# Lighter masks, narrower low halves of the queries, another order of VectorE's steps, and a new start, in attention followed by two feed-forward layers

## What was changed

Bias masks are written by one select on GpSimd that reads only the bias, where an addition read bias and mask. The low halves of the queries of a second unit are made of 320 columns where it was 384, and its tail queries are laid out ahead of the others for odd heads. The negative mean moves from VectorE to GpSimd, and the squares are of (sum - 1024 x), so that ScalarE waits for the SoLU alone. On GpSimd the split of x stands ahead of the split of the values. On VectorE one of the two copies of projections stands behind the score subtractions and the row maximum of h, and normalisation ahead of the weight split, the inversion and the additions. The full scan of s is made before the first item, and not after item 0. The idle matmuls at the start are 34 on zeros, and no longer wait for the identity. Token tiles 2 and 12 start at items 25 and 95 (26 and 97 before), and the parts of the hidden product and of the projection, and the items at which w_out is split, are cut otherwise.

```diff
--- before.py
+++ after.py
@@ -85,11 +85,11 @@
 NPJ = NC * (NT // 2)
 
 
-H_PARTS = ((0, 9, 9), (9, 14, 16), (16, 20, 24))
-PJ_PARTS = ((0, 5, 13), (13, 24, 24), (0, 13, 24))
+H_PARTS = ((0, 9, 9), (9, 13, 16), (16, 17, 24))
+PJ_PARTS = ((0, 5, 14), (14, 24, 24), (0, 13, 24))
 
 TOKEN_TILES = (0, 1, 9, 10, 2, 3, 4, 5, 6, 7, 8, 11, 12, 13, 14, 15, 16, 17)
-STARTS = [13, 19, 26, 34, 41, 49, 57, 63, 71, 77, 83, 89, 97, 103, 110, 116, 122, 128, 134]
+STARTS = [13, 19, 25, 34, 41, 49, 57, 63, 71, 77, 83, 89, 95, 103, 110, 116, 122, 128, 134]
 STEPS = 6
 END = STARTS[NT]
 STEP_AT = {}
@@ -108,7 +108,7 @@
 W_IN_FROM = 10
 W_OUT_LOAD = 10
 QK_LOAD = 5
-W_OUT_AT = [12, 15, 16, 18, 20, 21, 26, 28]
+W_OUT_AT = [13, 14, 16, 18, 20, 22, 24, 28]
 EARLY_FROM = 123
 
 
@@ -169,6 +169,13 @@
 
 def scales_slot(u):
     return BASE[u + 1] + 2
+
+
+def query_at(tile, e):
+
+    if tile == NQ - 1:
+        return 0 if e else CUT
+    return (tile - 2 + e) * P
 
 
 def buffer_of(load):
@@ -743,7 +750,7 @@
                 p = buffer_of(load)
                 pool.wait_ge(*behind)
                 pool.wait_ge(qk_hi_done, load + 1)
-                q_rows = (slice(DH, P), slice(0, QW[c]))
+                q_rows = (slice(DH, P), slice(0, CUT) if FIRST_KIND[u] else slice(e * TAIL, e * TAIL + CUT + TAIL))
                 k_cols = slice(QW[c], QW[c] + KN[c])
                 pool.tensor_tensor(qk_hi[p][q_rows], qk_raw[p][q_rows], qk_hi[p][q_rows].bitcast(F32),
                                    ALU.subtract).then_inc(q_lo_done, 1)
@@ -783,8 +790,10 @@
 
             def variance(t):
                 p = t % 2
+                pool.wait_ge(solu_done, t + 1)
+                pool.tensor_scalar(neg_mu[:, p:p + 1], solu_sum[:, p:p + 1], -1.0 / F1, None, ALU.mult).then_inc(mu_done, 1)
                 pool.wait_ge(sq_done, t + 1)
-                pool.tensor_scalar(var_eps[:, :], sq_sum[:, p:p + 1], 1.0 / F1, 1e-6, ALU.mult, ALU.add).then_inc(var_done, 1)
+                pool.tensor_scalar(var_eps[:, :], sq_sum[:, p:p + 1], 1.0 / F1 ** 3, 1e-6, ALU.mult, ALU.add).then_inc(var_done, 1)
                 pool.wait_ge(var_done, t + 1)
                 pool.tensor_tensor(rstd[:, p:p + 1], var_eps[:, :], minus_half[:, :], ALU.pow).then_inc(rstd_done, 1)
                 return rstd_done, t + 1
@@ -812,7 +821,8 @@
                 else:
                     blocks = bias[e][0][:, :].rearrange("p (j c) -> p j c", c=P)
                     masked, plain_ = blocks[:, 2:5:2, :], blocks[:, 3:5, :]
-                pool.tensor_tensor(masked, plain_, mask[:, :].unsqueeze(1).broadcast_to([P, 2, P]), ALU.add).then_inc(bias_masked, 1)
+                pool.affine_select(out=masked, in_=plain_, compare_op=ALU.is_ge, fill=MASKED, base=0,
+                                   pattern=[[0, 2], [-1, P]], channel_multiplier=1).then_inc(bias_masked, 1)
                 return bias_masked, load_of(u, e) + 1
 
             def mask_bias_tail(u):
@@ -832,10 +842,10 @@
                     behind = split_qk(u, e, behind)
                 for u, e in MASK_AT.get(n, ()):
                     behind = mask_bias_tail(u) if e is None else mask_bias(u, e)
+                if n in SPLIT_X_AT:
+                    behind = split_x(SPLIT_X_AT[n])
                 for u, e in VALUES_AT.get(n, ()):
                     behind = split_v(u, e)
-                if n in SPLIT_X_AT:
-                    behind = split_x(SPLIT_X_AT[n])
                 if r == 5:
                     behind = variance(t)
                 for i in range(W_IN_POOL):
@@ -891,6 +901,8 @@
                                          start=False, stop=True)
                         continue
                     p = buffer_of(load_of(u, part if e is None else e))
+                    if not c:
+                        q_at = query_at(tile, part if e is None else e)
                     q = qk_hi[p][:, q_at:q_at + P]
                     for lo_, hi_ in [(0, w)] if w <= BANK else [(0, w // 2), (w // 2, w)]:
                         ps = psum[:, at + lo_:at + hi_]
@@ -1075,10 +1087,11 @@
                         last = pe.matmul(bank(4 + k), gl, w2_hi[f][:, NC * P:], start=False, stop=(f == NF2 - 1))
                     last.then_inc(out_last, 1)
 
+            pe.wait_ge(zeros_done, 1)
+            unread = plain_mask[:, 0:P // 2].bitcast(BF16)
+            for _ in range(34):
+                pe.matmul(bank(H_BANK + 1, P), unread, unread, start=True, stop=True)
             pe.wait_ge(consts_done, 4)
-
-            for _ in range(20):
-                pe.matmul(bank(H_BANK + 1, P), ident_bf[:, :], ident_bf[:, :], start=True, stop=True)
             pe.wait_ge(heads_done, 1)
             for n in range(-2, END):
                 t, r = STEP_AT.get(n, (None, None))
@@ -1139,12 +1152,8 @@
             dve.wait_ge(cum_hi_done, 1)
             dve.tensor_tensor(cum_parts[NH:DH, :], cum_first[:, :], cum_parts[0:NH, :].bitcast(F32),
                               ALU.subtract).then_inc(cum_parts_done, 1)
-
-            def sum_all():
-
-                dve.tensor_tensor_scan(cum[:, :], s_pos[:, :], s_pos[:, :], 0.0, ALU.add, ALU.bypass).then_inc(cum_done, 1)
-
-                dve.memset(prob[:, PROB_AT[2] + SEQ:PROB_AT[2] + NQ * P], 0.0).then_inc(zeros_done, 1)
+            dve.tensor_tensor_scan(cum[:, :], s_pos[:, :], s_pos[:, :], 0.0, ALU.add, ALU.bypass).then_inc(cum_done, 1)
+            dve.memset(prob[:, PROB_AT[2] + SEQ:PROB_AT[2] + NQ * P], 0.0).then_inc(zeros_done, 1)
 
             def row_max(n, tile, e, col):
                 u, k = ITEM[n]
@@ -1257,11 +1266,10 @@
                 dve.scalar_tensor_tensor(out=es[:, :], in0=h_of(t), scalar=rden1[:, 0:1], in1=es[:, :],
                                          op0=ALU.mult, op1=ALU.mult,
                                          accum_out=solu_sum[:, p:p + 1]).then_inc(solu_done, 1)
-                dve.wait_ge(solu_done, t + 1)
-                dve.tensor_scalar(neg_mu[:, p:p + 1], solu_sum[:, p:p + 1], -1.0 / F1, None, ALU.mult).then_inc(mu_done, 1)
 
             def norm(t):
                 p = t % 2
+                dve.wait_ge(mu_done, t + 1)
                 dve.wait_ge(rstd_done, t + 1)
                 dve.tensor_scalar(es[:, :], es[:, :], neg_mu[:, p:p + 1], rstd[:, p:p + 1],
                                   ALU.add, ALU.mult).then_inc(ln_done, 1)
@@ -1287,35 +1295,33 @@
 
             for n in range(-2, END + 1):
                 t, r = STEP_AT.get(n, (None, None))
-                if r == 0 and t >= 3:
-                    copy_x2(2 * (t - 3) + 1)
                 if 0 <= n + 1 < ITEMS:
                     for tile, e, col in TILES[n + 1]:
                         row_max(n + 1, tile, e, col)
                 if r == 3:
                     max1(t)
+                if r == 0 and t >= 3:
+                    copy_x2(2 * (t - 3) + 1)
                 if r == 5:
                     solu(t)
                 if 0 <= n < PLAIN_ITEMS:
                     copy_plain(n)
-                    if n == 0:
-                        sum_all()
                 elif 0 <= n < ITEMS:
                     split_probs(n)
                 if n in SCALES_AT:
                     scale_pair(SCALES_AT[n])
                 if r == 4 and t >= 2:
                     copy_x2(2 * (t - 2))
+                if r == 0 and t >= 1:
+                    norm(t - 1)
                 if 0 <= n - W_IN_FROM - 1 < W_IN_PARTS - W_IN_POOL:
                     split_w_in(W_IN_POOL + n - W_IN_FROM - 1)
+                for u in range(UNITS):
+                    if BASE[u + 1] == n:
+                        invert(u)
                 for u, e in SUMS_AT.get(n, ()):
                     if u >= PLAIN:
                         add_parts(u, e)
-                for u in range(UNITS):
-                    if BASE[u + 1] == n:
-                        invert(u)
-                if r == 0 and t >= 1:
-                    norm(t - 1)
                 if r in (1, 2) and t >= 1:
                     split_ln(t - 1, r - 1)
                 if n in X_AT:
@@ -1437,8 +1443,8 @@
 
             def square(t):
                 p = t % 2
-                sc.wait_ge(mu_done, t + 1)
-                sc.activation(squares[:, :], es[:, :], ACT.Square, bias=neg_mu[:, p:p + 1],
+                sc.wait_ge(solu_done, t + 1)
+                sc.activation(squares[:, :], es[:, :], ACT.Square, scale=-float(F1), bias=solu_sum[:, p:p + 1],
                               accum_out=sq_sum[:, p:p + 1]).then_inc(sq_done, 1)
 
             def copy_ln(t, part):
@@ -1554,7 +1560,8 @@
         plain[:, e, :, 2] = kT[[h + e for h in plain_heads], :, :CUT]
 
     first = np.concatenate([qT[:, :, :CUT], kT[:, :, :CUT]], axis=2)
-    second = np.concatenate([qT[:, :, CUT:cut], tails, kT], axis=2)
+    second = np.stack([np.concatenate([tails[h], qT[h, :, CUT:cut], kT[h]] if h % 2 else
+                                      [qT[h, :, CUT:cut], tails[h], kT[h]], axis=1) for h in range(NH)])
 
     def twice(x):
```

## The program it belongs to

```python
def _attn_ref(q, k, v, s):                       # 4 batches, 8 heads, 576 tokens, head size 64
    scores = (1 / sqrt(64)) * np.matmul(q, k.transpose(0, 1, 3, 2))
    causal = np.triu(np.ones((S, S), dtype=bool), k=1)
    cum = np.cumsum(np.maximum(s, 0.0), axis=-1)
    bias = -(cum[:, :, :, None] - cum[:, :, None, :])
    scores = np.where(causal, -1e9, scores + np.minimum(bias, 0.0))
    attn = np.exp(scores - np.max(scores, axis=-1, keepdims=True))
    return np.matmul(attn / (np.sum(attn, axis=-1, keepdims=True) + 1e-09), v)

def _moe_ref(x, w_in, w_out, g_ln):              # 2304 tokens, 512 -> 1024 -> 512
    h = x @ w_in
    e = np.exp(h - np.max(h, axis=-1, keepdims=True))
    solu = h * e / (np.sum(e, axis=-1, keepdims=True) + 1e-09)
    mu, var = mean(solu), mean((solu - mu) ** 2)
    return ((solu - mu) / np.sqrt(var + 1e-06) * g_ln) @ w_out

def _moe2_ref(x, w_in, w_out):                   # 512 -> 2048 -> 512
    h = x @ w_in
    return (h * np.clip(h + 3.0, 0.0, 6.0) / 6.0) @ w_out
```

## Where the time went without the edit

| what | value |
|---|---|
| median of 3 runs | 851.11 us (849.8 to 851.65) |
| profiled execution, its own time | 850.69 us |
| span of the profile | 848.5 us |
| TensorE busy | 816.2 us (96%) |
| VectorE busy | 428.1 us (50%) |
| ScalarE busy | 396.8 us (47%) |
| GpSimd busy | 306.0 us (36%) |
| chain that ended last | PE 88%, DVE 5%, ACT 4%, issue 2% |

### One profiled run, no edit

The page is one execution under the profiler, slowest core; times in us unless marked ns, Lnnn a source line. Parts: engine busy times, 40 slices in busy tenths (PEclk is TensorE's granted clock), DMA queues, the critical chain, the costliest instruction groups (busy, mean ns, idle before and its releaser), DMA issues.

```text
span 848.5 us, 13551 instructions
## 1 busy us (share of the span) xinstructions
PE 816.2 (96%) x4820; PEld 738.0 (87%) x4820; DVE 428.1 (50%) x1052; ACT 396.8 (47%) x873; POOL 306.0 (36%) x396
## 2 busy tenths in 40 slices
PE   7987999999999999999999999999999999999998
PEld 6866898889899988989799999999999999999997
DVE  6877678777767786775543222322322222222222
ACT  4766678676666786652332533222222222222222
POOL 2665489767566887631753520000000000000000
PEclk9998999999999999999999999999999999999999
DMA  8643344444342533404031201001000001000000
GB/s 283 221 126 101 116 138 140 147 130 138 103 137 86 142 115 118 127 11 149 1 100 56 93 1 38 1 1 38 0 1 38 1 1 38 1 0 18 21 1 37
DMA packets 39856, 63.93 MB, mean 75 GB/s; under 512 B 4656, under 2 KB 22064, under 8 KB 39792
## 3 DMA queue, kind: packets, MB, share of 16 engines
q1 hardware_dynamic: 39792, 63.08, 23.5%
HBM read 58.27 MB, written 4.79 MB: 74 GB/s over the span
## 4 chain that ended last, share of the span: by engine, by line
PE 88%; DVE 5%; ACT 4%; issue 2%; POOL 0%; DVEq 0%; POOLq 0%; ACTq 0%
PE psum L1021 11%; PE psum L981 10%; PE psum L1045 8%; PE psum L1043 8%; PE psum L1044 8%; PE psum L1061 8%; PE psum L1062 8%; PE psum L1060 8%; PE psum L948 5%; PE psum L915 5%; PE psum L898 2%; PE psum L899 2%; PE psum L1000 2%; ACT prob L1381 2%; DVE prob L1174 1%
## 5 line engine op out<-in xcount | busy, mean ns | idle before, releaser
L1333 DVE SCALAR_TENSOR_TENSOR act<-act,psum 128x384 f32<-128x384 f32 x96 | 53.2, 554 | 283.7 <-ACT act L1493 283.7
L1493 ACT ACTIVATE act<-psum,three 128x384 f32<-128x384 f32 x96 | 55.9, 582 | 283.9 <-PE psum L1045 283.9
L1045 PE MATMUL psum<-x_hi,w_lo 128*128 128x384 f32 x384 | 129.5, 337 | 0.0
L1043 PE MATMUL psum<-x_hi,w_hi 128*128 128x384 f32 x384 | 129.4, 337 | 0.0
L1044 PE MATMUL psum<-x_lo,w_hi 128*128 128x384 f32 x384 | 129.0, 336 | 0.0
L1062 PE MATMUL psum<-w_hi,g_lo 128*128 128x512 f32 x282 | 111.5, 396 | 0.0
L1061 PE MATMUL psum<-w_lo,g_hi 128*128 128x512 f32 x282 | 111.4, 395 | 0.0
L1060 PE MATMUL psum<-w_hi,g_hi 128*128 128x512 f32 x282 | 109.7, 389 | 0.0
L1381 ACT ACTIVATE prob<-prob,nmax 128x128 f32<-128x128 f32 (+4 forms) x144 | 83.5, 581 | 24.5 <-DVE nmax L1174 23.9
L1403 ACT ACTIVATE p_hi<-psum 128x384 fp32r<-128x384 f32 (+1 forms) x112 | 54.6, 502 | 75.7 <-PE psum L915 45.2
L1021 PE MATMUL psum<-lnT_hi,w_out_hi 128*128 128x256 f32 x288 | 83.4, 290 | 1.1 <-DVE xT L1281 0.6
(11 more groups left out here) (119 smaller groups left out, 1830.6 us busy)
## 6 DMA issues: line engine op xcount, KB each, us to landing
qk_raw<-qk SPq DMA_DIRECT2D x32, 480.0 KB, 3.5
bias<-cum_dram SPq DMA_DIRECT2D x80, 128.0 KB, 3.4
v_raw<-v_rows SPq DMA_DIRECT2D x32, 160.0 KB, 2.3
bias_tail<-cum_dram SPq DMA_DIRECT2D x32, 144.0 KB, 3.7
qk_raw<-qk SPq DMA_DIRECT2D x16, 256.0 KB, 2.7
w_raw<-w_in SPq DMA_DIRECT2D x16, 256.0 KB, 3.2
w_raw<-w_out SPq DMA_DIRECT2D x16, 256.0 KB, 4.1
out<-out_sb SPq DMA_DIRECT2D x5, 768.0 KB, 3.6
```

The costliest lines, as they stand in the source:

```text
L1043: pe.matmul(ps, w2_hi[f][:, cols], xh, start=(c_ == 0), stop=False)
L1045: last = pe.matmul(ps, w2_lo[f][:, cols], xh, start=False, stop=(c_ == NC - 1))
```

## Measured

Run time went down by 0.61%.

The changed kernel takes 845.25 us (median of 6 runs, 843.67 to 846.42) beside 850.02 us before (6 runs, 849.02 to 851.65). The ratio is 0.9939, with a 95% interval from 0.9926 to 0.9952: faster by 0.6%, and within the range that was given. The profiled run took 843.93 us. The six runs fall in two groups, three at 843.7 to 844.5 us with a mean granted clock of 0.995 or 0.996 and three at 846.1 to 846.4 us with 0.992, and the profile is of the first group, so that its span is 6.8 us shorter where the medians differ by 4.8 us.

What follows compares the result with a forecast made beforehand. TensorE was taken to bound the kernel, so only its idle time and time at the lower clock could return: 1.8 + 0.4 + 2 = 4.2 us from 851.1 us, predicted 847.0 us, range 842.5 to 850.5 us.

Steps and rivals of the forecast that it cites:

- the crowded stretch: Between 40 and 100 us, where VectorE and ScalarE are behind and TensorE starves; 2 us of gain counted there.
- What bounds the kernel: Whole kernel: TensorE, busy for 816.2 of 848.5 us; only its idle time and time at the lower clock can return.
- the scan's hole: At the start: the 2.06 us scan stands between the first items; moved ahead, it gives about 1.8 us.
- The earlier clock: At the start: idle matmuls started about 1.5 us earlier bring the full clock sooner, an estimated 0.4 us.
- The row's wait: At the start: the profile's 1.8 us wait of the probabilities' transposition for a subtraction, taken to be the scan's hole.
- shorter statistics: In the stretch between 40 and 100 us: one of three changes sharing the 2 us counted there.
- the later copy: Between 40 and 100 us: the copy behind the subtraction, one of three changes sharing the 2 us.
- the spread splits of w_out: Between 40 and 100 us: one of three changes sharing the 2 us counted there.
- some 10 us: Between 40 and 100 us: the idle time and lower clock assumed there, of which 2 us were counted as gain.
- the 20.6 us of waiting for probabilities: Wait of the probabilities' transposition: 11.4 us low halves, 6.8 exponential, 1.8 subtraction; most put between 40 and 100 us.
- GpSimd counted for nothing: GpSimd loses perhaps a third of 36.4 us of masks, but TensorE hardly waits for it: no gain counted.
- The way to the slower side: Normalisation in 18 tiles may hold VectorE's queue half a microsecond more each, deepening holes between 40 and 100 us: about 854 us.

## Review

### Why the prediction was right

The prediction was 847.0 us, 4.2 us less than 851.1 us, made of 1.8 us for the scan, 0.4 us for an earlier full clock, and 2 us for the crowded stretch between 40 and 100 us. Measured were 845.25 us beside 850.02 us, 4.8 us less by the medians, ratio 0.9939.

**What bounds the kernel: right.** TensorE is busy for 97% of the span and does the same work; all of the gain is idle time or lower clock given back.

**The main cause: the new start and the new tables, about 2 us each by the medians. The start was predicted, with its size; the tables mostly were not.** With the start alone on the kernel before, the ratio was 0.9974 (0.9965 to 0.9983), which is 2.2 us of 851.05 us, against a forecast of 1.8 + 0.4 us. Part of that is the clock of the runs beside it: at like granted clock, among runs with a mean of 0.993 or more, it is 1.4 us (848.7 for 850.1 us), and 1.4 us is also what its trace keeps at the end of the span, of 1.7 us at the first row maximum of item 5. So nothing later eats much of it, since TensorE sets the pace behind it. With the starts of tiles, cuts and splits of w_out put back in the changed kernel, the ratio is 0.9964 (0.995 to 0.9977) beside 0.9939 (0.9926 to 0.9952), which is 2.1 us.

Of the start's two terms, the scan's hole was priced at 1.8 us and gave 1.46 to 1.47 us in each of the seven traces with the new start: so much does the lead grow from TensorE's first transposition of probabilities to the one behind the scan's old place (in the changed kernel from 0.94 us at 7.36 us to 2.40 us at 10.31 us). TensorE waited there for 1.75 us before and for 0.31 us after, and what is left is the wait for the exponential; before, too, the exponential's last instruction ended in the same moment as the row maximum that the profile names. The row's wait was taken as a whole gain, and what else would end it was not asked. The earlier clock was priced at 0.4 us and gave from 0.03 to 1.02 us, the lead at the first transposition in the seven traces (0.23 us with the start alone, 0.94 us in the changed kernel). The first product of 256 columns with `heads` took 0.78 us before, 0.63 us with the start alone, 0.47 us in the changed kernel, and again 0.78 us with the old tables or the old statistics, though the start is the same; the 0.4 us lie inside what came out, by luck as much as by reckoning. The Trainium skill, page "TensorE: Matmul & The Clock Gate", section "What's actually happening", says that "the default state is throttled, and activity releases the throttle". The traces agree: with the idle matmuls started at 1.04 us instead of 2.62 us these products were as quick as before or quicker, but not by the same amount in each run.

**The crowded stretch: the size was right in the trace, by luck, and the mechanism at most in part.** Forecast were 2 us from shorter statistics, the later copy and the spread splits of w_out, as a share of "some 10 us" of idle time and lower clock; there are 15.3 us (10.8 + 4.5), and of the 20.6 us of waiting for probabilities, "most" of which was put there, it holds 10.1 us. Between items 5 and 33 the changed kernel gains 2.1 us in its profile. But its idle time between 40 and 110 us is 10.7 us where it was 10.8 us. What fell is TensorE's work done at the lower clock, from 4.5 to 2.3 us lost. That part differs between runs of the same kernel: three of the six changed runs, with a mean clock of 0.992 in place of 0.995 or 0.996, took 846.1 to 846.4 us, 2 us more. VectorE's order, which the forecast counted on with the later copy, gives nothing here: with the old order the gain in the stretch is 2.0 us (the ratio is 0.9937, the changed kernel's own, though at like clock the old order is 1.4 us slower, 845.3 for 843.9 us). The statistics stay open: with the old ones the stretch gives 0.3 us, with less idle time (9.6 us) and more lost at the lower clock (5.3 us). The tables are what it needs: with the starts of tiles, cuts and splits of w_out as before, the stretch gives 0.3 us and the ratio is 0.9964 (0.995 to 0.9977). With tile 2 alone at its old item the trace gives 0.6 us, but the ratio of 0.9944 (0.9927 to 0.9962) can't be told from the changed kernel's, though at like clock it is 1.5 to 1.8 us slower; so which table it is, the splits of w_out of the forecast or the starts and cuts that it did not price, stays open. The timeline before shows what tile 2's earlier start moves: TensorE waits for 3.26 us at 79 us, then again for 0.85 us, and the nine hidden products of tile 2 come only at 85.4 us; in the changed kernel they fill the time right behind one wait of 2.50 us:

```profile
79.39 1.30 PE L915 MATMUL psum<-ident,prob 128*128 128x128 f32 x5 [3.26 <-DVE p_lo L1192]
...
82.40 0.87 PE L915 MATMUL psum<-ident,prob 128*128 128x128 f32 x3 [0.85 <-DVE p_lo L1192]
...
85.38 0.77 PE L981 MATMUL psum<-w_in_hi,xs_hi 128*128 128x512 f32 x1
```

```profile
75.21 1.30 PE L927 MATMUL psum<-ident,prob 128*128 128x128 f32 x5 [2.50 <-DVE p_lo L1201]
76.16 0.78 PE L993 MATMUL psum<-w_in_hi,xs_hi 128*128 128x512 f32 x1
...
80.49 0.49 PE L927 MATMUL psum<-ident,prob 128*128 128x128 f32 x3
```

The next transposition, at 80.49 us, no longer waits: VectorE caught up while TensorE was busy with the nine products.

**Missed: 1.5 us at the end.** The prediction looked only at the start and at 40 to 100 us. Behind the last items of attention, where only the first layer is left, TensorE waited for 1.28 us for the normalised tile and for 0.48 us for low halves of it; in the changed kernel that is 0.22 and 0.21 us. This needs two parts of the change at once. With the old tables the waits are 0.93 and 0.48 us and the stretch gives 0.3 us; with the old statistics they are 0.39, 0.42 and 0.95 us and it gives nothing; with either order of VectorE, either work of GpSimd or tile 2 at either item it gives 1.3 to 1.5 us. So the statistics are worth about 1.4 us by ratio (0.9956 without them, 0.9939 with them, though the intervals overlap), and at least by the traces much of that lies at the end, where the prediction had not looked. The chain from SoLU to normalisation is shorter by only 0.2 us (from 4.01 to 3.83 us, between the starts of the two, at the tile whose wait was 1.28 us). That the cuts of the hidden product and the projection decide how much of that chain is covered is argued and not shown: they were only put back together with the other tables.

**GpSimd counted for nothing: open.** A mask takes 0.42 us and not 0.76, and GpSimd does 16 us less than before. With its old work put back (21 us more than in the changed kernel) the ratio was 0.9944 (0.9926 to 0.9962) beside 0.9939, which speaks for no effect; at like granted clock that kernel took 2.2 or 1.1 us more than the changed one, and its trace gained 1.1 us in the crowded stretch for 2.1 us, which speaks for one.

**The way to the slower side, normalisation ahead of the additions, didn't happen.** It was priced at 854 us, by half a microsecond more of waiting in each tile. The wait for GpSimd's result is the same, 5.1 us for 5.0, and it is three waits, all between 380 and 440 us, at the end of the first layer; in the attention, where the additions stand, VectorE never waited for it. The forecast spread the sum over 18 tiles without asking how many waits it was. Normalisation itself takes 2.5 us more in all (19.4 for 16.9 us), above all in three of the 18, which take 1.80 to 2.07 us, each beside a subtraction on GpSimd; the whole shows no cost of it, as putting normalisation back behind the additions gave the same ratio and no faster run.

### What to carry to other kernels

A wait in front of the bottleneck engine is worth only the distance to what would end the wait next: a wait of 1.75 us at the start became 0.31 us, not zero. In a stretch where the bottleneck engine starves, look at the work that it can do in the hole and not only at making its supplier faster, and price the low clock only where that engine is busy. Look for waits behind the stage that a change is named after: here 1.5 us lay there, and two parts of the change gave them only together. Where a kernel's runs differ in their mean granted clock, compare runs at like clock too, before equal medians are read as "worth nothing".

### What the runs showed of the hardware

- The same scan of 32x576 took 2.06 us at 9.35 us in the kernel before, while GpSimd's subtraction of w_in ran from 8.92 to 10.20 us, and 1.35 us ahead of the first item in all seven traces with the new start, while GpSimd was idle. The Trainium skill, page "SBUF — State Buffer", section "Who interferes with whom", says that a VectorE instruction with two inputs in SBUF contends with a GpSimd instruction that reads SBUF, and that the one that comes second blocks. The trace agrees: the scan is 0.71 us longer, and GpSimd held on for 0.85 us after its start. No run tried the scan there with GpSimd idle.
- A hole of about the same size does not always bring the clock down. Behind the hole near 55 us (TensorE waited for 2.5 to 2.7 us in each trace) the granted clock fell in the kernel before, with the start alone, with the old order, with the old statistics and with GpSimd's old work, and stayed at 1.00 in the changed kernel, with the old tables and with tile 2 at item 26.
- Normalisation of 128x1024 on VectorE took from 0.80 to 2.07 us in one trace of the changed kernel, and from 0.77 to 1.39 us before. Each of the 65 normalisations over 0.9 us in the eight traces ended 0.54 to 0.56 us after the end of a GpSimd instruction that ran beside its beginning; where GpSimd did nothing, one took 0.80 to 0.82 us. No run moved one of the two alone. The longest, with the two GpSimd instructions beside it:

```profile
319.54 0.88 POOL L755 TENSOR_TENSOR qk_hi<-qk_raw,qk_hi 64x320 fp32r<-64x320 f32 x1
...
320.41 2.07 DVE L1274 TENSOR_SCALAR es<-es,neg_mu,rstd 128x1024 f32<-128x1024 f32 x1
320.50 1.43 POOL L758 TENSOR_TENSOR qk_lo<-qk_raw,qk_hi 128x576 fp32r<-128x576 f32 x1
```
